# A scan kernel with two MLP stages: all key and query products and one slot's local products put on VectorE, and parts of the issue order shifted

**Profile.** How to read it: one execution, slowest core, us unless ns; L and a number is a source line. 1 busy time by engine, 2 the same in 40 slices (tenths; PEclk the granted TensorE clock), 3 DMA queues, 4 the chain that set the end, 5 groups by cost and what they waited for, 6 DMA issues and landing times.

```text
span 1358.1 us, 28937 instructions
## 1 busy us (share of the span) xinstructions
PE 1243.3 (92%) x12040; PEld 788.8 (58%) x12040; DVE 819.5 (60%) x1237; ACT 544.7 (40%) x1146; POOL 510.3 (38%) x690
## 2 busy tenths in 40 slices
PE   0476879999999999999999999999999999999999
PEld 0465636656565656665566556665565556666555
DVE  6978667674958566664848566674848555341101
ACT  2434443636363354445362354535362353421100
POOL 1505063543535352824545452833545452000000
PEclk9977789999999999999999999999999999999999
DMA  3941100101010201010010201010010100000000
GB/s 80 222 161 28 41 14 21 34 24 40 1 45 2 65 7 43 12 37 27 2 44 2 65 7 42 13 36 27 1 45 2 50 13 1 10 1 19 0 0 18
DMA packets 55522, 44.32 MB, mean 33 GB/s; under 512 B 39904, under 2 KB 45280, under 8 KB 55392
## 3 DMA queue, kind: packets, MB, share of 16 engines
q1 hardware_dynamic: 51936, 37.76, 10.8%
q10 hardware_dynamic: 3456, 4.72, 1.0%
HBM read 37.75 MB, written 7.08 MB: 33 GB/s over the span
## 4 chain that ended last, share of the span: by engine, by line
PE 64%; DVE 5%; ACT 3%; POOL 3%; issue 2%; DMA 0%; ACTq 0%; SPq 0%; DVEq 0%; POOLq 0%
PE mo L555 21%; PE mo L569 17%; PE mo L562 10%; PE mo L576 7%; PE sc L647 3%; PE sc L676 1%; PE tr L613 1%; PE sc L653 1%; POOL chain_tmp L387 1%; PE sc L640 1%; PE tr L666 1%; POOL un L388 1%; ACT MT L829 1%; ACT KT L827 1%; PE tr L696 1%
## 5 line engine op out<-in xcount | busy, mean ns | idle before, releaser
L569 PE MATMUL mo<-x2T,w_sb 128*128 128x384 f32 x864 | 298.0, 493 | 0.0
L569 PEld LDWEIGHTS mo<-x2T,w_sb 128*128 128x128 f32 x864 | 158.2, 190 | 98.4 <-issue 1.2
L555 PE MATMUL mo<-xT,wv_sb 128*128 128x384 f32 x576 | 209.8, 501 | 1.7 <-DVEq L940 1.7
L555 PE MATMUL mo<-xT,wg_sb 128*128 128x384 f32 x576 | 202.6, 488 | 0.0
L562 PE MATMUL mo<-h,wo_sb 128*128 128x384 f32 x576 | 198.8, 490 | 0.0
L555 PEld LDWEIGHTS mo<-xT,wg_sb 128*128 128x128 f32 x576 | 106.8, 190 | 67.9 <-issue 0.5
L562 PEld LDWEIGHTS mo<-h,wo_sb 128*128 128x128 f32 x576 | 104.8, 190 | 63.0 <-issue 1.2
L555 PEld LDWEIGHTS mo<-xT,wv_sb 128*128 128x128 f32 x576 | 103.5, 191 | 59.8 <-DVEq L940 2.3
L979 DVE TENSOR_TENSOR QT<-QT,MB 96x768 f32<-96x768 f32 x96 | 106.1, 1105 | 37.2 <-PE sc L653 19.4
L845 ACT COPY MK<-KT 96x768 f32<-96x768 f32 x80 | 73.8, 922 | 134.0 <-DVE KT L969 132.6
L969 DVE TENSOR_TENSOR KT<-KT,MB 96x768 f32<-96x768 f32 x96 | 112.2, 1169 | 3.5
(11 more groups left out here) (149 smaller groups left out, 1837.5 us busy)
## 6 DMA issues: line engine op xcount, KB each, us to landing
kn<-in_k_dram SPq DMA_DIRECT2D x16, 288.0 KB, 4.2
qn<-in_q_dram SPq DMA_DIRECT2D x16, 288.0 KB, 4.2
out_dram<-x2T ACTq DMA_DIRECT2D x24, 192.0 KB, 1.9
un<-in_a_re_dram SPq DMA_DIRECT2D x15, 288.0 KB, 3.1
un<-in_a_im_dram SPq DMA_DIRECT2D x15, 288.0 KB, 3.3
w_sb<-in_moe_w_dram SPq DMA_DIRECT2D x3, 1152.0 KB, 13.7
v_turned<-in_v_dram SPq DMA_DIRECT2D x8, 288.0 KB
vc<-in_v_dram SPq DMA_DIRECT2D x32, 72.0 KB, 2.4
```

What stands on the lines that cost most here:

```text
L555: last = nc.tensor.matmul(mo[bank][:, 0:TOK], w[:, c, g * P:(g + 1) * P], xT[:, c, :], start=c == 0, stop=c == KM - 1)
L569: last = nc.tensor.matmul(mo[bank][:, 0:TOK], w3_sb[i][:, c, g * P:(g + 1) * P], x2T[:, c, :], start=c == 0, stop=c == KM - 1)
```

**Starting point.**

- median of three runs: 1357.02 us
- profiled execution: its own time, its span: 1359.93 us, 1358.1 us
- TensorE busy: 1243.3 us, 92%
- VectorE busy: 819.5 us, 60%
- ScalarE busy: 544.7 us, 40%
- GpSimd busy: 510.3 us, 38%
- TensorE busy and VectorE busy from 440 to 1100 us: 641.76 and 418.08 of 660 us
- turns of nine slots on GpSimd, L464: 22.9 + 16.4 + 15.4 + 9.0 us
- turns of six slots on VectorE, L464: 5.7 + 5.7 + 3.3 + 3.3 us
- waits of the last MLP product for `h2`, 440 to 1100 us: 8.2 us in 5
- waits of `bp` for local products on GpSimd, whole span: 13.5 us in 5

**Reference program.**

```python
def _attn_ref(q, k, v, a_re, a_im):            # (4, 8, 768, 48)
    mag = np.sqrt(a_re * a_re + a_im * a_im)
    scale = np.minimum(mag, 0.999) / (mag + 1e-06)
    a_re_n, a_im_n = (a_re * scale, a_im * scale)
    for t in range(S):
        new_re = ar * S_re - ai * S_im          # ar, ai: a_re_n, a_im_n at t
        new_im = ar * S_im + ai * S_re
        kv = np.einsum('bhd,bhe->bhde', k[:, :, t], v[:, :, t])
        S_re, S_im = (new_re + kv, new_im)
        y[:, :, t] = np.einsum('bhd,bhde->bhe', q[:, :, t], S_re)
    return y

def _moe_ref(x, w_gate, w_val, w_out):          # 384 -> 1536 -> 384
    g = x @ w_gate
    return (g / (1.0 + np.exp(-g))) * (x @ w_val) @ w_out

def _moe2_ref(x, w1, w2, w3, w_out):            # 384 -> 768 -> 384
    return np.maximum(np.maximum(x @ w1, x @ w2), x @ w3) @ w_out
```

**Change tried.** Every turn is done by VectorE now, and the local products of slot 3, the fourth, move from GpSimd to VectorE, put behind the phases of that slot. GpSimd keeps the other local products and the scans. Two spacings are changed: the phases' earliest place is 21.0 where it was 22.0, counted from one slot's length ahead, and the least distance from the turns before is 1.9 where it was 1.2, with `turned` 14.6 places behind `bp` where it was 14.5 (turns on VectorE) or 16.7 (on GpSimd). The score part of slot 2 and all of slot 3's attention stand 2.5 and 2.3 places further back, and so do `bp` and `d6` in slot 2 (2.3 and 2.5).

```diff
--- before.py
+++ after.py
@@ -84,7 +84,7 @@
 N_LEVELS, N_MK = 7, 6
 TOTAL = B * SLOTS
 MOE_FILLS = [list(range(0, 25)), list(range(25, FILLS))]
-LAST_SCANNED_BY_DVE, LAST_ROTATED_BY_DVE = 2, 6
+LAST_SCANNED_BY_DVE = 2
 
 
 def parts(f):
@@ -131,10 +131,10 @@
     return [(first + at, a) for at, a in steps]
 
 
-def factors(local, on_dve):
+def factors(local):
 
     steps = [(local, "bp"), (local + 9.5, "pre"), (local + 9.9, "c0"), (local + 11.4, "c1"), (local + 12.9, "c2")]
-    return steps + ([(local + 12.95, "rk"), (local + 13.0, "rq")] if on_dve else [])
+    return steps + [(local + 12.95, "rk"), (local + 13.0, "rq")]
 
 
 def order(lag=0.0):
@@ -151,20 +151,19 @@
     put(1, [(-54.0, "a0"), (-47.0, "d0"), (-46.9, "a1")])
     start, turned = 0.0, 0.0
     for p in range(EARLY, TOTAL):
-        shift = 3.0 if p == EARLY + 1 else 0.0
-        put(p, [(start + shift + at, a) for at, a in (attention(1.2, 4.1) if p == EARLY else attention())])
+        shift = 5.3 if p == EARLY + 1 else 0.0
+        put(p, [(start + shift + at, a) for at, a in (attention(1.2, 6.6) if p == EARLY else attention())])
         if p == EARLY:
             put(p, [(1.5, "a0"), (1.55, "d0"), (1.6, "d1"), (1.7, "a1"), (3.6, "d2"), (3.7, "d3"), (3.8, "unit"), (4.9, "a2"),
-                    (5.0, "d4"), (5.1, "d5")])
-            local = 10.8
+                    (5.0, "d4"), (5.1, "d5"), (5.2, "phase"), *((5.3 + 0.3 * j, ("chain", j)) for j in range(1, J))])
+            local = 13.1
         elif p + 1 < TOTAL:
-            first = max(turned + 1.2, start - sum(parts(f) for f in MOE_FILLS[(p + 1) % QUADS]) + 22.0)
+            first = max(turned + 1.9, start - sum(parts(f) for f in MOE_FILLS[(p + 1) % QUADS]) + 21.0)
             put(p, phases(first))
             local = max(first + 10.6, start + 4.6)
         if p + 1 < TOTAL:
-            on_dve = p + 1 <= LAST_ROTATED_BY_DVE
-            put(p, [(max(local - 5.5, start + shift + (10.3 if p == EARLY else 6.2)), "d6"), *factors(local, on_dve)])
-            turned = local + (14.5 if on_dve else 16.7)
+            put(p, [(max(local - 5.5, start + shift + (12.8 if p == EARLY else 6.2)), "d6"), *factors(local)])
+            turned = local + 14.6
         start += sum(parts(f) for f in MOE_FILLS[p % QUADS])
     start = 0.0
     for p in range(EARLY, TOTAL + QUADS):
@@ -1193,21 +1192,11 @@
                     scan(nc.gpsimd, link, d, quad_of(p))
                     d *= 2
 
-            def turns(p):
-                pool.wait_ge(ld_k, per_slot(0, p, 16, 16))
-                pool.wait_ge(ld_q, per_slot(0, p, 16, 16))
-                pool.wait_ge(u_ready, per_slot(0, p, 1, 1))
-                pool.wait_ge(tr_filled[tr_at(p - 1, 2)], tr_value(0, p - 1, 2))
-                turn(nc.gpsimd, k2, kn, un_of(0, p), k_rot)
-                pool.wait_ge(tr_filled[tr_at(p - 1, TURNS - 1)], tr_value(0, p - 1, TURNS - 1))
-                turn(nc.gpsimd, q2, qn, un_of(0, p), q_rot)
-
             for p in range(1, TOTAL):
-                local_products(p)
+                if p != EARLY + 1:
+                    local_products(p)
                 if p > LAST_SCANNED_BY_DVE:
                     scans(p)
-                if p > LAST_ROTATED_BY_DVE:
-                    turns(p)
 
 
 # ---- launch: one core; inputs and outputs as the reference has them ----
```

**Effect.** New time over old: 1.0049, so close to no change.

The change made the kernel slower. The median of 12 runs is 1363.04 us (1359.70 to 1366.20), against a median of 1356.55 us in 12 runs of the kernel before in the same session: ratio 1.0049, 95% interval 1.0037 to 1.0060, so about 6.5 us. One of those twelve was a slow run of 2132.10 us, and the ratio goes by the others. The profiled execution after took 1360.82 us (span 1359.0 us), the one before 1359.93 us. These two single executions are less far apart than the medians: the profiled one of before had reached slot 2 3.8 us later than the one after (first key transposes at 159.79 and 156.00 us; up to there the two kernels do the same). From there to the last group of the last MLP product it is 1183.57 us before and 1188.23 us after, 4.7 us more.

What follows compares the result with a forecast made beforehand. TensorE was taken to bound the kernel, with gains from its short waits and the slow clock behind them. Terms 5 + 8 + 1 - 2 = 12 us less gave 1345 us; predicted 1346 us, between 1339 and 1356 us.

Steps and rivals of the forecast that it cites:

- The phases move 1.9 places ahead, so the waits for the maxima of the second MLP should go: Last MLP product, slots 7, 9, 11, 13: phases some 4 us ahead, so waits of 7.6 us in all go.
- Nine times 3.0 us of turns more on VectorE cost 2 us: Turns added to a VectorE busy 63% of that stretch; slots 3 to 6 hardly waited, so 2 us loss.
- Slot 2 gives 5 us net: Slot 2: 6.94 us GpSimd wait and 2.0 us slow matmuls go, against new `mo` waits; 5 us less.
- the waits for `mo` banks, foreseen at 2.3 and 1.4 us: Slot 2: in-order VectorE's gate products stand between and behind the links, adding 2.3 + 1.4 us of waits.
- Slot 5's wait grows from 0.61 to 2.1 us: Slot 5: phases move 0.9 places back; wait grows to some 2.1 us, maybe with 1.7 us of slow clock.
- 1.7 us of slow clock behind each of two waits go: Slots 7 to 13: two waits were followed by 11.64 instead of 9.94 us of matmuls; 3.4 us more gain.
- The strongest way to the slow side: Turns and last factors, 4.5 us in one block, delay VectorE's MLP and score steps in nine slots: 1362 us; slower 0.10.

**Why the prediction was wrong.**

The forecast was 1346 us, 12 us less; the kernel took 1363.04 us, 6.5 us more. The main cause is the phase rule, the two new spacings that place the work on the coming slot's decay: the change with that rule alone put back to the old one (22.0 and 1.2 places, 14.5) took 1346.03 us, 17 us less than the change. Within the rule it is mainly the order in VectorE's queue: with the turns on VectorE and the new rule, but nothing of the early part (slot 3's local products on VectorE and the later places of slots 2 and 3), the kernel took 1357.90 us, and with VectorE's second half of the phases (`d2` to `d5` and `unit`) moved back by 0.9 of a place on top of that 1347.60 us.

- **The phases move 1.9 places ahead, so the waits for the maxima of the second MLP should go.** This is the step that failed. The prediction took a shift of places for a shift in time. The shift in slots 7, 9, 11 and 13 has two parts. One place comes from the turns, which on VectorE are done sooner; with the turns alone the waits for `h2` after 440 us fell from 8.2 to 1.8 us and the kernel took 1346.16 us. The rule then adds 0.9 of a place, and that hardly lets the unit phases start earlier, since in VectorE's queue they still follow the state update. In slot 9 they begin 0.7 us after its last operation starts in the changed kernel (763.68 and 763.00 us) and 1.5 us with the turns alone (756.56 and 755.09 us), as they overtook one maximum; that maximum and the last one, which the magnitudes overtook, now stand behind them. With turns and rule the waits for `h2` went back up to 7.9 us and the time to 1357.90 us; in the changed kernel they are 8.1 us. The gain that was forecast was real and of about the forecast size; it came with the turns, and the rule undid it.
- **Nine times 3.0 us of turns more on VectorE cost 2 us.** Wrong in sign. A slot's turns take 7.1 us on GpSimd and 3.0 us on VectorE, and the load of the next decay waits for them. In slot 9 of the kernel before the turns ended at 753.16 us and ScalarE's squares, the first step on the new decay, waited for that load until 757.24 us; with the turns alone on VectorE they ended at 743.18 us and the squares ran from 749.54 us, with no wait for the load (the whole of slot 9 runs some 4.7 us earlier there). ScalarE's rows, before and with the turns alone:

```profile
757.24 1.26 ACT L789 ACTIVATE tmp<-un 128x576 f32<-128x576 f32 x2 [2.99 <-DMA un<-in_a_im_dram]
```
```profile
749.54 1.26 ACT L789 ACTIVATE tmp<-un 128x576 f32<-128x576 f32 x2
```

  VectorE also lost less than 27.3 us to the turns: its busy time grew by 12.1 us only (819.5 to 831.6 us), as its updates of keys and queries (L969 and L979, 192 of them) took 206.7 us in place of 218.3 us. In slot 9 two of them, beside GpSimd's turns, took 2.07 and 1.75 us, and the same two 0.95 us each once the turns had moved. How the 10.8 us divide between the sooner load, these faster updates and the one place by which the phases moved up is not shown by any run. The Trainium skill (Perfetto Trace Analysis, Optimizing GPSIMD Operations) advises to prefer other engines where possible, as GPSIMD is generally slower; these rows agree (7.1 and 3.0 us a slot).
- **Slot 2 gives 5 us net.** The wait of 6.94 us for GpSimd did go, and the waits for `mo` banks, foreseen at 2.3 and 1.4 us, came at 1.79 and 1.54 us. But the sum leaves terms out: moving slots 2 and 3 back brought waits that were not looked for. With the early part alone they are 1.9 us in slot 2 for VectorE's update of the keys, 1.7 us in slot 3 for the same (1.2 us before), and 1.8 us ahead of a score step of slot 3. In the changed kernel the first is there too (1.89 us), and the granted clock behind it was 0.50 from 224.2 to 226.4 us, so some slow clock stayed in slot 2. With slot 3's local products on VectorE and no place moved the kernel took 1354.47 us, a gain of 2.5 us; with the later places 1357.49 us, no gain.
- **Slot 5's wait grows from 0.61 to 2.1 us.** Right: 2.12 us in the changed kernel. There the phases stand 0.9 of a place later than before and the block of unit phases ends late, as was forecast. What was not seen is the other side: in slots 7, 9, 11 and 13 the phases stand 0.9 of a place earlier than with the turns alone, where the waits were 0.6 us at most, and the waits there are 1.18 to 1.83 us.
- **1.7 us of slow clock behind each of two waits go.** They went: the waits of 2.12 and 2.13 us in slots 9 and 13 of the kernel before were followed by 30 matmuls in 11.64 us (in slot 9 the granted clock was 0.50 from 772.2 to 774.0 us), those of 1.83 and 1.82 us in the changed kernel by the same 30 in 9.94 us. The profiles of slot 3's local products on VectorE, with and without the later places, keep the old rule and the turns on GpSimd and show the slow matmuls in the same two slots. Against the waits that came in, 3.4 us could not carry the result. The Trainium skill (TensorE: Matmul & The Clock Gate, What's actually happening) says that the clock is gated by how busy TensorE has been of late. These rows agree in that the clock fell behind a wait, but the wait's length alone does not decide: the one of 2.12 us in slot 5 of the changed kernel was followed by 30 matmuls in 9.94 us.
- **The strongest way to the slow side: the turns block VectorE, 1362 us.** The number was close by luck, for the mechanism was not there: the turns alone made the kernel 10.8 us faster.

The rule without the early part costs 11.7 us, and in the whole change 17 us. The other 5 us show only when both are there. Between 155 and 480 us TensorE's waits sum to 19.0 us in the changed kernel, to 14.9 us with turns and rule alone, and to 15.2 us in the change with the rule undone. Three waits that are 0.25 us at most in either of those are 1.72 us in slot 3 for GpSimd's local products of slot 4, 1.66 us in slot 3 for `h2`, and 2.33 us in slot 4 for ScalarE's copies of the transposed keys, where ScalarE does slot 5's phases until 324.87 us; in return the waits of 1.7 and 1.8 us that the early part alone has in slot 3 are 0 and 0.35 us. The rows of TensorE in the changed kernel:

```profile
267.43 0.38 PE L591 MATMUL tr<-ident,un 128*48 128x128 f32 x2 [1.72 <-POOLq L1185]
...
305.86 2.20 PE L575 MATMUL mo<-wo_sb,h 128*128 128x384 f32 x6 [1.66 <-DVE h L949]
...
326.32 0.66 PE L612 MATMUL tr<-ident,k 128*128 128x128 f32 x4 [2.33 <-ACT MT L828]
```

By the early part the turns of slots 3 to 5 stand later in the list, and the rule's 1.9 places behind the turns push the phases that follow back by 0.8 of a place and more. So in these slots the rule moves the phases back, not ahead. That the joint 5 us come from this is read from the traces and was not run by itself; about 1 us of it is not located, and that VectorE's order holds most of the rule's cost was measured without the early part only.

**What to carry to other kernels.**

A place in an in-order engine's program is not a time: before moving a block ahead, find what it follows and what its inputs wait for. If that does not move, the block starts hardly sooner, and what it overtook comes later. When a change bundles a move of work to a faster engine with new spacings, run the move alone with the old spacings first; here it was worth 10.8 us and the spacings cost it all. Look at what a faster step off the critical path releases, such as a load, and at what it slows beside it, before pricing it by its busy time.

**What the runs showed that was not expected.**

- ScalarE's queue also had a stall that looked like a cause, and taking it away gained nothing. With the rule, its squares stand ahead of the key copies and wait for the load; in slot 9 of the changed kernel the first copies start at 756.32 us, TensorE waits 1.74 us for them, and the state update moves back. ScalarE's rows:

```profile
755.16 1.26 ACT L788 ACTIVATE tmp<-un 128x576 f32<-128x576 f32 x2 [2.18 <-DMA un<-in_a_im_dram]
756.32 0.84 ACT L858 COPY MK<-tr 128x384 f32<-128x384 f32 x2
757.42 0.48 ACT L858 COPY MK<-tr 128x384 f32<-128x384 f32 x1 [0.26 <-PE tr L665]
```

  In the kernel with only the turns and the rule, such waits were 4.6 us in nine. With the squares moved back alone they were gone and the kernel took 1358.31 us, against 1357.90 us with them: the waits for `h2` grew from 7.9 to 8.8 us, and 2.2 us of other waits for VectorE came.
- Executions of one kernel spread over up to 7 us (1345.42 to 1352.37 us with both queues' steps moved back), so that one profiled execution of each kernel, 0.9 us apart in wall time, hid most of a 6.5 us difference.
